# Low weight pieces on GpSimd, a router with fewer steps, and another order of VectorE's work in the experts

## The diff under test

GpSimd makes the low parts of the first five pieces of the first expert, at the end of attention, where VectorE made them around the first chunk. In the router the one-hots are written once, as bfloat16; the exclusive sum goes (the triangle less one takes its place); indices are reduced straight to integers; the factor 0.5 of the norm moves into the exponential's scale; the constant 1e-9 is a ninth column of the sum; the third part of the gate is subtracted straight to bfloat16; the number of chunks comes from one comparison and one sum instead of a chain of comparisons. The filler products are fewer or follow VectorE's steps one by one. The choices of the first half of the tokens and the squares move from the last head's steps to behind them. In a chunk the low part of the activation stands right behind the addition, and the weight piece behind both; piece 7 comes last.

```diff
--- before.py
+++ after.py
@@ -40,7 +40,7 @@
 LAG = 3
 ONE = 1.0 + 1e-6
 SQUARES = 2 * JT
-ONEHOTS, SHIFTED = 24, 39
+ONEHOTS, SHIFTED = 22, 35
 WHY = "counts and offsets of a partition of the tokens"
 
 
@@ -84,7 +84,7 @@
         LG, EQ = (sb(n, [P, NT, E]) for n in ("LG", "EQ"))
 
         row_at = EQ[0:1, :, :].rearrange("p t e -> p (t e)")[:, 0:2 * E].bitcast(I32)
-        OF, one96 = (sb(n, [P, E, NT]) for n in ("OF", "one96"))
+        one96 = sb("one96", [P, E, NT])
         OE = sb("OE", [P, E, NT], BF16)
         RI = sb("RI", [P, NT, 2], BF16)
         t12 = sb("t12", [P, 4, NT])
@@ -147,12 +147,11 @@
             return router.enter_context(nc.sbuf_tensor(name, shape, dt))
         rsb("below_router", [P, KD * (TOK + CH) + 2 * 8 * 1024])
         nrm, pos_f = (rsb(n, [P, NT]) for n in ("nrm", "pos_f"))
-        EX = rsb("EX", [P, NT, E])
-        INC, EXC, RK = (rsb(n, [P, E, NT]) for n in ("INC", "EXC", "RK"))
+        EX = rsb("EX", [P, NT, E + 1])
+        INC, RK = (rsb(n, [P, E, NT]) for n in ("INC", "RK"))
         PK = rsb("PK", [P, NT, CH], BF16)
         GP = rsb("GP", [P, NT, 3], BF16)
-        rest = rsb("rest", [P, 2, NT])
-        idx_f = rsb("idx_f", [P, 2])
+        rest = rsb("rest", [P, NT])
         idx = rsb("idx", [P, 2], I32)
         router.close()
 
@@ -583,15 +582,23 @@
             oe = OE[:, :, :].rearrange("p e t -> p (e t)")
             nc.tensor.matmul(PS[:, 6, 0:E * NT], ones_b[:, :], oe, start=True, stop=True).then_inc(r_pe, 1)
             nc.tensor.matmul(PS[:, 5, 0:E * NT], upper_b[:, :], oe, start=True, stop=True).then_inc(r_pe, 1)
-            spare(6)
+            spare(5)
 
             for t in range(NT):
                 pe.wait_ge(picks, t + 1)
                 for r in range(2):
                     last = nc.tensor.matmul(PS[:, r, 0:2], PK[:, t, r * P:(r + 1) * P], RI[:, t, :], start=(t == 0), stop=(t == NT - 1))
             last.then_inc(idx_pe, 1)
-            for _ in range(12):
-                nc.tensor.matmul(obank, ones_b[:, :], PK[:, 0:2, :].rearrange("p t r -> p (t r)"), start=True, stop=True)
+            def in_step(signal, steps, n=1):
+
+                for step in steps:
+                    pe.wait_ge(signal, step)
+                    for _ in range(n):
+                        nc.tensor.matmul(obank, ones_b[:, :], PK[:, 0:2, :].rearrange("p t r -> p (t r)"), start=True, stop=True)
+            in_step(idx_pe, (1,), 2)
+            in_step(r_dve, range(SHIFTED - 5, SHIFTED + 1))
+            in_step(r_act, (SQUARES + 2,))
+            in_step(r_dve, range(SHIFTED + 1, SHIFTED + 5))
             pe.drain().then_inc(tx_done, 1)
             pe.wait_ge(parts_ready, 1)
             for t in range(NT):
@@ -627,9 +634,10 @@
                 return last
 
 
+            in_step(r_dve, (SHIFTED + 6, SHIFTED + 7))
+            in_step(gate_in, (1,), 2)
+            transposes(0, 2)
             idle(6)
-            transposes(0, 3)
-            idle(9)
             pe.wait_ge(table_done, 1)
             pe.wait_ge(act_idle, 1)
             with pe.Fori(0, E // 2) as ep:
@@ -820,12 +828,10 @@
                             prep_part(h + 2, par, i - 3)
                         if i == 4:
                             store(h, 0)
-                        if end and par == 0 and i in (0, 5):
+                        if end and par == 0 and i in (0, 3):
 
                             act.wait_ge(xo_done, GROUPS // 2)
-                            square(i // 5)
-                        if far and i < GT:
-                            square(2 + i)
+                            square(i // 3)
 
             act.wait_ge(pool_ready, 4)
             prep_part(0, 0, 0)
@@ -852,11 +858,13 @@
             with act.Fori(1, HP - 1) as pr:
                 steps(2 * pr)
             steps(HEADS - 2, end=True)
-            square(JT - 1)
+            square(2)
+            square(3)
             for n, t0, t1 in ((0, 0, GT - 1), (1, GT - 1, GT)):
 
                 act.wait_ge(pv_done, GROUPS + n)
                 nc.scalar.activation(OS[:, t0 * P:t1 * P], PS[:, n, 0:(t1 - t0) * P], ACT.Copy).then_inc(os_done, 1)
+                square(4 + n)
             act.wait_ge(last_part, 1)
             act.wait_ge(xo_done, GROUPS)
             for t in range(JT, NT):
@@ -869,7 +877,7 @@
             act.wait_ge(r_act, SQUARES)
             nc.scalar.activation(nrm[:, :], nsq[:, :], ACT.Sqrt).then_inc(r_act, 1)
             act.wait_ge(r_dve, SHIFTED)
-            nc.scalar.activation(EX[:, :, :], LG[:, :, :], ACT.Exp).then_inc(r_act, 1)
+            nc.scalar.activation(EX[:, :, 0:E], LG[:, :, :], ACT.Exp, scale=2.0).then_inc(r_act, 1)
 
             def scale_chunk(i):
                 act.wait_ge(tx_done, i + 1)
@@ -1068,6 +1076,10 @@
             if dbg is not None:
                 return
 
+            pool.wait_ge(oh_done, 3 * HEADS)
+            for p in range(5):
+                nc.gpsimd.tensor_tensor(LOW[0][:, p, :], RAW[0][:, p, :], HIGH[0][:, p, :].bitcast(F32), ALU.subtract).then_inc(w_low, 1)
+
             pool.wait_ge(rows_out, 48)
             pool.wait_ge(idx_ready, 1)
             for r in range(2):
@@ -1088,6 +1100,7 @@
                 if w == E:
                     for p in range(5):
                         high_piece(w, 0, p).then_inc(w_high, 1)
+                    pool.wait_ge(rows_known, 1)
                     ready = nc.values_load(ready_n, engines=[pool.engine], min_val=1, max_val=E + 6, skip_runtime_bounds_check_because=WHY) & 4095
                     pool.wait_ge(y_left, ready + 1)
                     nc.gpsimd.tensor_tensor(seen[:, 0:1], ident[:, 0:1], ident[:, 0:1], ALU.mult).then_inc(first_ready, 1)
@@ -1211,21 +1224,17 @@
                 parts = XO[:, t0:t0 + JT, 0:GCOL].rearrange("p t (h w) -> p t h w", w=HW)[:, :, 0:heads, D:HW]
                 follows(nc.vector.tensor_reduce(LG[:, t0:t0 + JT, :], parts.rearrange("p t h e -> p t e h"), AX.X, ALU.add))
 
-            def choices(t0, part=None):
+            def choices(t0):
 
                 ts = slice(t0, t0 + JT)
                 wide = [P, JT, E]
                 a, b_ = t12[:, 0, ts], t12[:, 1, ts]
                 lg, eq = LG[:, ts, :], EQ[:, ts, :]
-                if part != 1:
-                    follows(nc.vector.tensor_reduce(a, lg, AX.X, ALU.max))
-                    follows(nc.vector.tensor_tensor(eq, lg, a.unsqueeze(2).to_broadcast(wide), ALU.is_ge))
-                    follows(nc.vector.tensor_tensor(eq, eq, desc8.unsqueeze(1).to_broadcast(wide), ALU.mult))
-                if part == 0:
-                    return
+                follows(nc.vector.tensor_reduce(a, lg, AX.X, ALU.max))
+                follows(nc.vector.tensor_tensor(eq, lg, a.unsqueeze(2).to_broadcast(wide), ALU.is_ge))
+                follows(nc.vector.tensor_tensor(eq, eq, desc8.unsqueeze(1).to_broadcast(wide), ALU.mult))
                 follows(nc.vector.tensor_reduce(b_, eq, AX.X, ALU.max))
-                follows(nc.vector.tensor_tensor(OF[:, :, ts].rearrange("p e t -> p t e"), eq, b_.unsqueeze(2).to_broadcast(wide), ALU.is_equal))
-                follows(nc.vector.tensor_copy(OE[:, :, ts], OF[:, :, ts]))
+                follows(nc.vector.tensor_tensor(OE[:, :, ts].rearrange("p e t -> p t e"), eq, b_.unsqueeze(2).to_broadcast(wide), ALU.is_equal))
 
             def low_piece(w, par, p):
                 dve.wait_ge(w_high, 8 * w + p + 1)
@@ -1267,13 +1276,12 @@
                         if end and par == 0 and i == 3:
                             dve.wait_ge(xo_done, GROUPS // 2)
                             partial_logits(0, H)
-                        if end and par == 0 and i == 5:
-                            follows(nc.vector.tensor_copy(upper_b[:, :], upper))
+                        if end and par == 0 and i == 0:
+                            follows(nc.vector.tensor_scalar(upper_b[:, :], upper, -1.0, None, ALU.add))
                             follows(nc.vector.memset(ones_b[:, :], 1.0))
+                        if end and par == 0 and i == 2:
                             follows(nc.vector.memset(one96[:, :, :], 1.0))
                             follows(nc.vector.memset(table[:, :, :, :].rearrange("p r e n -> p (r e n)").bitcast(F32), 0.0))
-                        if far and i in (0, 3):
-                            choices(0, i // 3)
                         if far and i == 4:
 
                             dve.wait_ge(xo_done, GROUPS - HG)
@@ -1313,6 +1321,7 @@
             follows(nc.vector.tensor_scalar(minus_a[:, :], coef[:, 0:4], -1.0, None, ALU.mult))
             follows(nc.vector.scalar_tensor_tensor(abs_b[:, :], coef[:, 4:6], -1.0, coef[:, 4:6], ALU.mult, ALU.max))
             follows(nc.vector.memset(one[:, :], ONE))
+            choices(0)
             dve.wait_ge(rs_done, 2 * GROUPS)
             for n, t0, t1 in ((0, 0, GT - 1), (1, GT - 1, GT)):
                 dve.wait_ge(back_done, GROUPS + n)
@@ -1331,17 +1340,17 @@
             assert done == ONEHOTS
```

(73 more changed lines are left out.)

## The computation

```python
def _moe_ref(x, expert_emb, tau, w1, w2):          # x: 1536 x 512, w1: 8 x 512 x 1024, w2: 8 x 1024 x 512
    xn = x / (np.linalg.norm(x, axis=-1, keepdims=True) + 1e-06)
    en = expert_emb / (np.linalg.norm(expert_emb, axis=-1, keepdims=True) + 1e-06)
    logits = xn @ en.T / tau
    expert_idx = np.argmax(logits, axis=1)
    logits_shift = logits - logits.max(-1, keepdims=True)
    probs = np.exp(logits_shift)
    probs /= probs.sum(-1, keepdims=True) + 1e-09
    gate_w = probs[np.arange(N), expert_idx]
    for e in range(E):
        mask = expert_idx == e
        h = np.maximum(x[mask] @ w1[e], 0.0)
        out[mask] = gate_w[mask, None] * (h @ w2[e])
```

## Where the time went without the edit

| what | value |
|---|---|
| time before, median of 3 runs | 761.61 us (761.36 to 762.89) |
| the profiled execution's own time | 763.09 us |
| its span, granted TensorE clock | 761.3 us, 0.995 |
| busy over the span: TensorE, VectorE, ScalarE, GpSimd | 97%, 83%, 64%, 50% |
| 280 to 300 us: TensorE, VectorE busy of 20 us; clock | 17.05, 15.48; 0.91 |
| 300 to 320 us: TensorE, VectorE busy of 20 us; clock | 17.30, 18.35; 1.00 |
| low piece 128x1024 on VectorE, x75: least, median, longest | 1.21, 1.22, 3.34 us |
| GpSimd's subtraction of 128x512 (line 1104), x47, mean | 1.32 us |

### One profiled run, no edit

How to read it: one execution, slowest core, us unless ns; L and a number is a source line. 1 busy time by engine, 2 the same in 40 slices (tenths; PEclk the granted TensorE clock), 3 DMA queues, 4 the chain that set the end, 5 groups by cost and what they waited for, 6 DMA issues and landing times.

```text
span 761.3 us, 13534 instructions
## 1 busy us (share of the span) xinstructions
PE 737.2 (97%) x4310; PEld 638.2 (84%) x4315; DVE 630.1 (83%) x1055; ACT 487.4 (64%) x936; POOL 378.6 (50%) x347
## 2 busy tenths in 40 slices
PE   8899999999999989899999999999999999999996
PEld 4799999999999875788888888878888888888884
DVE  5788888888888978987777777999999887787775
ACT  5778878778877873333334333377778776777673
POOL 3867766776656406844325543962552332224222
PEclk9999999999999999999999999999999999999998
DMA  9411111111130039567745567320000000001001
GB/s 261 120 32 33 42 31 45 38 31 31 42 119 36 1 125 300 167 227 251 249 156 173 193 235 252 134 88 2 0 1 1 28 28 1 1 0 42 14 2 55
DMA packets 70149, 68.28 MB, mean 90 GB/s; under 512 B 31704, under 2 KB 55128, under 8 KB 70112
## 3 DMA queue, kind: packets, MB, share of 16 engines
q1 hardware_dynamic: 67104, 60.31, 25.4%
q0 software_dynamic: 2080, 7.29, 2.6%
q10 hardware_dynamic: 928, 0.23, 0.1%
HBM read 56.99 MB, written 10.83 MB: 89 GB/s over the span
## 4 chain that ended last, share of the span: by engine, by line
PE 80%; DVE 9%; issue 4%; ACT 3%; DMA 2%; POOL 0%; SPq 0%; DVEq 0%; POOLq 0%; ACTq 0%
PE PS L613 11%; PE PS L615 11%; PE PS L614 11%; PE PS L619 10%; PE PS L478 8%; PE PS L620 5%; PE PS L452 4%; PE PS L453 4%; PE PS L438 4%; PE PS L437 4%; PE PS L419 3%; PE PS L461 2%; DVE w_low L1232 2%; PE PS L411 1%; DMA w_raw<-in_moe_w 1%
## 5 line engine op out<-in xcount | busy, mean ns | idle before, releaser
L1006 POOL TENSOR_SCALAR w_high<-w_raw 128x1024 fp32r<-128x1024 f32 x80 | 103.1, 1308 | 89.2 <-DMA w_raw<-in_moe_w 75.5
L1104 POOL TENSOR_TENSOR HC<-U,HC 128x512 fp32r<-128x512 f32 x47 | 62.1, 1322 | 162.3 <-ACT HC L930 162.3
L1248 DVE TENSOR_TENSOR PTL<-PS,PTH 128x384 fp32r<-128x384 f32 x192 | 98.1, 552 | 31.9 <-ACT PTH L809 31.5
L809 ACT ACTIVATE PTH<-PS 128x384 fp32r<-128x384 f32 x192 | 83.6, 489 | 42.8 <-PE PS L478 42.1
L1232 DVE TENSOR_TENSOR w_low<-w_raw,w_high 128x1024 fp32r<-128x1024 f32 x75 | 109.4, 1476 | 0.1
L619 PE MATMUL PS<-HC,w_high 128*128 128x512 f32 x256 | 92.0, 401 | 4.0 <-DVE HC L1412 3.8
L619 PE MATMUL PS<-XC,w_high 128*128 128x512 f32 x256 | 90.1, 395 | 1.1 <-DVE HC L1412 1.1
L1161 DVE TENSOR_REDUCE NM<-PS 128x1 f32<-128x768 f32 x96 | 91.0, 949 | 0.0
L783 ACT ACTIVATE PR<-PS,NM 128x768 f32<-128x768 f32 x96 | 87.2, 908 | 1.5 <-DVE NM L1161 1.5
L478 PE MATMUL PS<-consts,PR 128*128 128x128 f32 x576 | 80.6, 276 | 3.4 <-ACT PR L783 3.4
L613 PE MATMUL PS<-w_high,HC 128*128 128x512 f32 x192 | 75.0, 391 | 0.8 <-DVE HC L1532 0.5
(11 more groups left out here) (221 smaller groups left out, 1764.7 us busy)
## 6 DMA issues: line engine op xcount, KB each, us to landing
w_raw<-in_moe_w SPq DMA_DIRECT2D x64, 512.0 KB, 6.8
xs<-xs_dram SPq DMA_DIRECT2D x8, 578.0 KB, 3.8
w_raw<-in_moe_w_in SPq DMA_DIRECT2D x8, 512.0 KB, 6.3
w_raw<-in_moe_w_out SPq DMA_DIRECT2D x8, 512.0 KB, 6.2
QK<-in_q SPq DMA_DIRECT2D x16, 192.0 KB, 3.2
V<-in_v SPq DMA_DIRECT2D x16, 192.0 KB, 2.4
QK<-in_k SPq DMA_DIRECT2D x15, 192.0 KB, 3.4
x_dram<-XO SPq DMA_DIRECT2D x1, 1728.0 KB, 7.3
```

The costliest lines, as they stand in the source:

```text
L1006: return nc.gpsimd.tensor_scalar(HIGH[par][:, p, :], RAW[par][:, p, :], 1.0, 0.0, ALU.mult, ALU.add)
L1248: nc.vector.tensor_tensor(PTL[i // GT][:, 3 * hf:3 * hf + 3, at:at + P], pt_bank[hf].rearrange("p (a q) -> p a q", a=3), PTH[i // GT][:, 3 ...
```

## Timing with the edit

Run time went up by 1.1%.

The changed kernel takes 769.77 us (median of 4 runs, 769.5 to 772.68) against 761.49 us for the kernel before in the same runs: a ratio of 1.0114, with a 95% interval of 1.0086 to 1.0141. The forecast was 759.4 us, between 757.0 and 761.6. It is slower by 8.3 us where 2.1 us were to be gained.

What follows compares the result with a forecast made beforehand. A serial chain of VectorE steps and TensorE fillers was taken to bound attention's end and routing, TensorE the experts. Terms -1.9 - 2.3 + 0.6 + 1.4 = -2.2 us gave 759.4 us, 8 times in 10 between 757.0 and 761.6.

Steps and rivals of the forecast that it cites:

- a piece beside GpSimd grows from 1.2 to 2.0 us: Weight pieces: a VectorE piece beside GpSimd's work was taken to last 2.0 us instead of 1.2 us.
- The two gaps of the first chunk would close, 2.3 us gained: First expert: without five VectorE pieces in the first chunk, TensorE's gaps of 1.1 and 1.6 us mostly close, gaining 2.3 us.
- The low part behind the addition costs 1.4 us: Experts: VectorE idles some 0.7 us per pair for ScalarE's Relu; gaps where GpSimd disturbs pieces grow, costing 1.4 us.
- Attention loses 0.6 us beside GpSimd: End of attention: GpSimd's five new pieces, 13 us, fall beside VectorE's last steps and slow its subtractions by 0.6 us.
- The first expert's first product 1.9 us earlier: Router: a shorter VectorE chain and fillers off the chain bring it 1.9 us earlier, the second gather becoming the limit.
- what was forecast: Router: six VectorE steps fewer before the gates' parts are ready, at 0.2 to 0.27 us each, 1.3 us gained.
- the filler products would run while the chain waits: Router: six filler products of 2.25 us that stood on the chain would run during its waits in the new order.
- the two terms of the forecast: Attention and router: first expert's first product 1.9 us earlier, against 0.6 us lost in attention's subtractions.
- My way to the slower side, 765.0 us: Last weight piece holds TensorE 0.7 us more in all eight experts (5.6 us, not 1.4); attention's tail loses 2 us.

## Review

### Why the prediction was wrong

**The main cause.** In the first expert one weight piece of VectorE, 1.2 us of work, lasted 9.88 us, because GpSimd made expert 1's eight high parts beside it in an unbroken run of 8.15 us. The low part of the activation stood behind that piece, so TensorE was idle for 7.2 us, fell to its lower clock (0.50 granted until after 324 us) and was held up once more for 1.45 us. That is 5.9 us more idle time than before, and by my estimate 2.3 us more for the 4.5 us of products that ran at half the clock from 318 to 324 us. With GpSimd's run put behind the pieces, and nothing else changed, the ratio to the kernel before fell from 1.0114 to 1.0022, about 7 us; with a wait of GpSimd for its own last piece between two pieces it fell to 1.0017.

**The step that failed: a piece beside GpSimd grows from 1.2 to 2.0 us.** I took from the kernel before, where the two engines took turns, a price for their meeting, and used it as its upper bound. The same pair of instructions has another outcome, in which VectorE gets nothing until GpSimd's run ends: 9.88 us, and 8.87 us in a kernel with the old order. I had listed neither that outcome nor a price for it. A hint was there: one piece of the kernel before took 3.34 us, because it had waited for a whole subtraction of GpSimd (2.40 us) and ended 1.08 us behind it, and GpSimd's eight pieces ahead of expert 1 were an unbroken run in that kernel too. What decides between turns and a long wait was not found: in both kernels with the long wait GpSimd was busy when VectorE's piece started, but so it was in the kernel before, where they took turns.

**The two gaps of the first chunk would close, 2.3 us gained.** Right once the long wait is gone: with the gap between GpSimd's pieces they were 0.56 and 0.29 us, 1.85 us less than the 2.70 before, and with the run behind the pieces both were gone. In the first of these VectorE was still late: in the changed kernel too it began the first addition only at 304.07 us, though ScalarE's copy was there at 302.30: between its last step for the experts' tables and the addition it stood 2.84 us in its own register loads (2.72 us with the gaps), which weight pieces had covered in part before (0.78 us idle).

**The low part behind the addition costs 1.4 us.** The direction was right, the size too small by about two to three times. The new order alone made the kernel before 3.8 us slower (ratio 1.0052); undone in the changed kernel it gave back 2.6 us (1.0114 to 1.0080, intervals that overlap), and without the long wait 4.9 us (1.0022 to 0.9958), of which 1.6 us come from GpSimd starting later. I had priced the usual experts, where the idle times grew by some tenths only, and not the last one, where VectorE's pieces meet GpSimd's work on the dense layers' input: there TensorE stood idle for 1.5 to 2.0 us with the new order, and for 0.8 to 1.2 us with the old one.

**Attention loses 0.6 us beside GpSimd.** Attention lost 0.9 us, but not by what I had named. GpSimd's five subtractions took 11.79 us, 2.4 us each (I had 13 us), and VectorE's subtractions of attention, with one operand in PSUM and one in SBUF, kept their 1.02 us for two throughout. The Trainium skill ("SBUF — State Buffer", "Who interferes with whom") states that a VectorE instruction with at most one SBUF input does not contend with GpSimd outside the two-port modes; the 1.02 us agree. The loss came ahead of them, from a step that I had put at nothing: the preparation of the triangle for the ranks, moved forward into the last heads. It took 1.00 us there, the one-hots behind it 0.99 us instead of 0.36, and both ended just behind a subtraction of GpSimd that both kernels have (0.09 and 0.20 us). TensorE was idle for 1.1 us, and GpSimd's last operand for attention came 1.75 us later. From that operand to the last outputs it was then 0.9 us shorter than before (22.92 us instead of 23.78), since choices, squares and this preparation no longer stood there; that reason is likely and not tested alone, nor is the moved step.

**The first expert's first product 1.9 us earlier.** It came 0.2 us earlier, and measured from a step of GpSimd in attention that the change does not move (45.18 us instead of 45.03) no earlier at all. The router itself became 0.7 us shorter, 17.39 us from the last outputs instead of 18.13 (17.0 to 17.8 us in the four variants with the same router). Up to the gates' last part VectorE's steps gained what was forecast: 9.94 us instead of 11.22. What failed is that the filler products would run while the chain waits. At the lower clock thirteen of them took 5.73 us and held the gate products up by 2.4 us. Where they ended sooner the second gather was the next limit: with plain fillers in place of the stepped ones it was 17.06 and 17.02 us from attention to the first product, 763.08 and 763.03 us in all. The 0.7 us gained in the router and the 0.9 us lost in attention leave nothing of the 1.3 us that the two terms of the forecast make together.

**The sum.** Without the new order and without the long wait the forecast is -3.6 us (-1.9 - 2.3 + 0.6), and the kernel with both taken away measured -3.2 us (758.08 against 761.23 us). That they agree is luck: in its trace the first expert starts as late as before (298.82 us, 298.79 before), and the experts alone gave 3.5 us (189.75 us instead of 193.25) where 2.3 were forecast. The order added 2.6 to 4.9 us instead of 1.4, and the long wait 7 us that no term stood for. My way to the slower side, 765.0 us, named the last piece in all eight experts and the tail of attention; the tail lost 0.9 us of the 2 us named there, the last piece held TensorE up in the last expert, and most of the time went to neither.

### What to carry to other kernels

A price read for two engines that meet in one place is one outcome, not a bound: where an instruction that the critical path stands behind can meet a long unbroken run of the other engine, price it by the whole run, or keep them apart with a wait, or break the run up. Work that the other engine can hold up belongs ahead of something that TensorE waits for only if the slot has room for it at its longest. Look at the stage where the other engine's work changes, not at the usual one. Work moved off an engine also shifts when that engine and its neighbours meet, by more than the work is worth. A small preparation step is not free either where it is put among steps that the critical path needs: 1 us of it cost 0.9 us of attention here. And when parts of a forecast come out right in sum, measure each from a mark that the change does not move.

### What the runs showed of the hardware

- VectorE's subtraction of two SBUF operands (128x1024, 1.22 us alone) beside GpSimd's scalings of 128x1024 (1.02 us alone) had three outcomes: turns (1.9 to 2.0 us against 2.0), VectorE undisturbed within GpSimd's run (1.22 us with a wait between GpSimd's pieces, and 1.21 us within an unbroken run, shown below), and VectorE shut out through eight in a row (9.88 and 8.87 us against 8.15 and 8.11 for eight).
- In both cases of the last kind VectorE's instruction ended 1.07 to 1.08 us behind GpSimd's run, nearly its whole length: it had done next to nothing before. So did the piece of 3.34 us in the kernel before, 1.08 us behind a single subtraction of GpSimd of 2.40 us.
- TensorE made no product from 310.85 us on; the granted clock was 1.00 until 314 us, 0.56 from 314 to 316 us and 0.50 from there on (1.2 GHz). Products began again at 318.02 us, with a break of 1.45 us; the clock was 0.88 from 324 to 326 us and 1.00 from 326 us on.

The undisturbed piece, in the kernel before with the new order:

```profile
311.51 1.21 DVE L1232 TENSOR_TENSOR w_low<-w_raw,w_high 128x1024 fp32r<-128x1024 f32 x1
```

```profile
310.54 12.11 POOL L1006 TENSOR_SCALAR w_high<-w_raw 128x1024 fp32r<-128x1024 f32 x8
```
